# A weight's low parts in six pieces among the first angles, and other banks and another order for the first mix

**Profiler page.** How to read it: one execution, slowest core, us unless ns; L and a number is a source line. 1 busy time by engine, 2 the same in 40 slices (tenths; PEclk the granted TensorE clock), 3 DMA queues, 4 the chain that set the end, 5 groups by cost and what they waited for, 6 DMA issues and landing times.

```text
span 584.3 us, 10102 instructions
## 1 busy us (share of the span) xinstructions
PE 535.9 (92%) x3738; PEld 490.5 (84%) x3738; DVE 397.2 (68%) x598; ACT 347.8 (60%) x576; POOL 225.3 (39%) x196
## 2 busy tenths in 40 slices
PE   1798999999999999989999999999999999999955
PEld 0367777887787788879999999999899998999944
DVE  4889888887888867899218982069950399711860
ACT  7997887776878766747217761256732377612531
POOL 1172243332424152834725722365332355304430
PEclk9899999998999999989999999999999999999987
DMA  9708759272736552010020010120101201001011
GB/s 233 171 17 340 174 177 231 62 185 78 166 97 150 142 180 83 1 41 1 1 73 10 1 40 1 42 81 2 40 1 40 81 0 39 2 1 40 1 41 45
DMA packets 63193, 45.45 MB, mean 78 GB/s; under 512 B 51120, under 2 KB 58032, under 8 KB 62896
## 3 DMA queue, kind: packets, MB, share of 16 engines
q1 hardware_dynamic: 63152, 44.91, 27.0%
HBM read 35.40 MB, written 9.44 MB: 77 GB/s over the span
## 4 chain that ended last, share of the span: by engine, by line
PE 66%; DVE 16%; ACT 7%; issue 7%; POOL 2%; DMA 1%; SPq 0%; DVEq 0%; POOLq 0%; ACTq 0%
PE bank L591 12%; PE bank L592 12%; PE bank L593 12%; PE bank L360 6%; PE bank L372 6%; DVE gate L1501 5%; PE bank L400 4%; PE bank L382 4%; PE bank L405 3%; PE bank L423 2%; PE bank L437 2%; DVE wtrl L1429 2%; PE bank L440 2%; DVE gate L1451 1%; DVE x L1451 1%
## 5 line engine op out<-in xcount | busy, mean ns | idle before, releaser
L1482 DVE TENSOR_TENSOR x<-bank,xt 128x384 f32<-128x384 f32 x24 | 13.4, 558 | 95.5 <-PE bank L593 95.5
L1501 DVE SCALAR_TENSOR_TENSOR gate<-x,cw,gate 128x384 f32<-128x384 f32 x96 | 72.7, 817 | 0.0
L1632 POOL TENSOR_TENSOR kk<-kk,tb 128x384 f32<-128x384 f32 x21 | 25.6, 1219 | 111.8 <-ACT tb L788 111.4
L372 PE MATMUL bank<-qt,kt 96*128 96x128 f32 x384 | 52.4, 280 | 7.5 <-DVE kt L1234 4.2
L372 PEld LDWEIGHTS bank<-qt,kt 96*128 96x128 f32 x384 | 46.7, 191 | 10.3 <-ACT qt L812 3.8
L1669 POOL TENSOR_TENSOR ul<-x,uh 128x384 fp32r<-128x384 f32 x24 | 23.9, 1020 | 78.5 <-ACT uh L1036 78.5
L591 PE MATMUL bank<-wtrh,zch 128*128 128x384 f32 x144 | 48.5, 337 | 1.0 <-DVE im L1445 0.6
L593 PE MATMUL bank<-wtih,zsl 128*128 128x384 f32 x144 | 48.1, 334 | 0.0
L591 PE MATMUL bank<-wtih,zsh 128*128 128x384 f32 x144 | 48.1, 334 | 0.0
L592 PE MATMUL bank<-wtrl,zch 128*128 128x384 f32 x144 | 48.1, 334 | 0.0
L592 PE MATMUL bank<-wtil,zsh 128*128 128x384 f32 x144 | 48.1, 334 | 0.0
(11 more groups left out here) (177 smaller groups left out, 1656.5 us busy)
## 6 DMA issues: line engine op xcount, KB each, us to landing
kk<-k_dram SPq DMA_DIRECT2D x8, 576.0 KB, 5.8
qq<-q_dram SPq DMA_DIRECT2D x8, 576.0 KB, 7.7
vv<-v_dram SPq DMA_DIRECT2D x8, 576.0 KB, 6.4
x_dram<-gate SPq DMA_DIRECT2D x16, 288.0 KB, 4.5
xt<-x_dram SPq DMA_DIRECT2D x4, 1152.0 KB, 5.4
re<-a_re_dram SPq DMA_DIRECT2D x7, 576.0 KB, 4.0
im<-a_im_dram SPq DMA_DIRECT2D x7, 576.0 KB, 5.0
wtr<-w_tr_dram SPq DMA_DIRECT2D x1, 2304.0 KB, 8.8
```

Source lines behind the costliest of these rows:

```text
L372: last = nc.tensor.matmul(bA[j][:, n * P:(n + 1) * P], kt[0:D2, cols], qt[0:D2, c % 2, cols], start=True, stop=True)
L1501: nc.vector.scalar_tensor_tensor(half(gatec, i), x2c[:, m, th * TH + n:th * TH + n + TH], cw[:, m, n:n + 1], half(gatec, i), ALU.mult, ALU ...
```

**Timings so far.**

- time, median of 3: 584.72 us (581.29 to 585.18)
- profiled execution: 586.12 us, span 584.3 us, mean granted clock 0.981
- TensorE busy: 535.9 us, 92% of the span
- VectorE busy: 397.2 us, 68%
- ScalarE busy: 347.8 us, 60%
- GpSimd busy: 225.3 us, 39%
- chain that ended last: TensorE 66%, VectorE 16%, ScalarE 7%, issue 7%, GpSimd 2%
- VectorE's `wtrl`, line 1429, in that chain: 2%

**Reference program.**

```python
# B, H, S, D = 4, 8, 768, 48; C = H * D = 384
def attn(q, k, v, a_re, a_im):                    # complex decay, real and imaginary state
    mag = sqrt(a_re**2 + a_im**2); scale = minimum(mag, 0.999) / (mag + 1e-6)
    for t in range(S):
        S_re, S_im = ar*S_re - ai*S_im + k_t v_t^T, ar*S_im + ai*S_re
        y[t] = q_t @ S_re

def moe(x, w_theta, w_tok_r, w_tok_i, w_ch):      # x: (B, S, C)
    theta = x @ w_theta
    zr, zi = x * cos(theta), x * sin(theta)
    u = x + einsum('ts,bsd->btd', w_tok_r, zr) + einsum('ts,bsd->btd', w_tok_i, zi)
    return u + maximum(u @ w_ch, 0)

def moe2(x, w_val, conv_w, w_out):
    gate = sigmoid(causal_conv5(x, conv_w))
    return (gate * (x @ w_val)) @ w_out
```

**Modification.** VectorE's `low_wtr` subtracts one chunk of 128 rows of the weight at a time, six times in place of twice, and no longer at the end of the attention's last slot but among the `turns`, `zs` and `low_cos` of batch 0, in a new function `first_trig`. ScalarE computes the sines and cosines of chunks 0 and 1 and the high parts of chunk 0 before its last copy of x. The first three angle chunks go to banks 0, 1 and 6 in place of 6, 7 and 0; the wait for all of `xx` stands before the third chunk, no longer before the first. The first mix (`first_mix`) takes all six tiles in each of the chunks 0 to 3, tiles 0 to 2 in the chunks 4 and 5, and at the end tiles 3 to 5 with the chunks 4 and 5; its tile 5 is in bank 3 in place of 6. The mixes of the other batches keep their banks and their order.

```diff
@@ -184,8 +184,8 @@
         bY, bD, bG, bF = banks[4:8]
 
         bXT = banks[6:8]
-        bTheta = [[banks[i] for i in js] for js in ((6, 7, 0, 3, 4, 5), (0, 6, 7, 6, 7, 1))]
-        bMix = [banks[i] for i in (0, 2, 6, 1, 7, 6)]
+        bTheta = [[banks[i] for i in js] for js in ((0, 1, 6, 3, 4, 5), (0, 6, 7, 6, 7, 1))]
+        bMix = [[banks[i] for i in js] for js in ((0, 2, 6, 1, 7, 3), (0, 2, 6, 1, 7, 6))]
         bOut = [banks[i] for i in (1, 2, 0, 3, 4, 5)]
 
 
@@ -319,6 +319,9 @@
 
         def theta_bank(b, c):
             return bTheta[0 if begins(b) else 1][c][:, 0:C]
+
+        def mix_bank(b, i):
+            return bMix[0 if begins(b) else 1][i][:, 0:TH]
 
         def angle_tiles(b, c):
 
@@ -605,13 +608,15 @@
 
             def theta(b, th):
 
-                if th == 0:
+                if th == 0 and not begins(b):
                     pe.wait_ge(xx_done, b * NC + NC)
                 pe.wait_ge(xth_done, b * U + KT * (th + 1))
                 pe.wait_ge(xtl_done, b * U + KT * (th + 1))
                 for c in range(th * CH, (th + 1) * CH):
                     if not later(b):
-                        if c == CH + 1:
+                        if c == CH - 1:
+                            pe.wait_ge(xx_done, NC)
+                        elif c == CH + 1:
                             pe.wait_ge(x_done, B * NC)
                     elif c == 0:
                         pe.wait_ge(gv_done, b * U - U + 1)
@@ -628,7 +633,7 @@
             def mix_step(b, i, c):
 
                 th, m = divmod(i, KT)
-                o = bMix[i][:, 0:TH]
+                o = mix_bank(b, i)
                 rows = slice(c * C + m * P, c * C + (m + 1) * P)
                 cols = slice(th * TH, (th + 1) * TH)
                 three(o, [t[:, rows] for t in z[1]], [t[:, cols] for t in wt_row(0, c)], c == 0, False)
@@ -636,22 +641,38 @@
                 if c == NC - 1:
                     last.then_inc(tok_ps, 1)
 
-            def mix(b, first, pending):
-
-                if first:
-                    pe.wait_ge(tfrac, CH)
-                else:
-                    pe.wait_ge(o_done, b * U - U + KT)
-                    pe.wait_ge(tfrac, b * NC + CH + 1)
+            def z_of(b, c):
+                pe.wait_ge(zh_done, b * 2 * NC + 2 * (c + 1))
+                for zl in zl_done:
+                    pe.wait_ge(zl, b * NC + c + 1)
+
+            def first_mix(b):
+
+                pe.wait_ge(tfrac, CH)
                 for c in range(NC):
-                    if first and c % CP == 0:
-                        pe.wait_ge(wrl_done, c // CP + 1)
+                    pe.wait_ge(wrl_done, c + 1)
+                    if c % CP == 0:
                         pe.wait_ge(wil_done, c // CP + 1)
-                    pe.wait_ge(zh_done, b * 2 * NC + 2 * (c + 1))
-                    for zl in zl_done:
-                        pe.wait_ge(zl, b * NC + c + 1)
-                    for m in range(KT):
-                        mix_step(b, m, c)
+                    z_of(b, c)
+                    for i in range(KT):
+                        mix_step(b, i, c)
+                    if c == 0:
+                        pe.wait_ge(tfrac, CH + 1)
+                    if c < NC - 2:
+                        for i in range(KT, U):
+                            mix_step(b, i, c)
+                for i in range(KT, U):
+                    for c in range(NC - 2, NC):
+                        mix_step(b, i, c)
+
+            def mix(b, pending):
+
+                pe.wait_ge(o_done, b * U - U + KT)
+                pe.wait_ge(tfrac, b * NC + CH + 1)
+                for c in range(NC):
+                    z_of(b, c)
+                    for i in range(KT):
+                        mix_step(b, i, c)
 
                 for i in range(KT, U):
                     if i == KT + 1 and pending:
@@ -698,7 +719,10 @@
 
             def blocks(b0):
                 def batch(b, first, pending, more):
-                    mix(b, first, pending)
+                    if first:
+                        first_mix(b)
+                    else:
+                        mix(b, pending)
                     channels(b, first, more)
                     if more:
                         theta(b + 1, 0)
@@ -946,6 +970,10 @@
                 copy_x(b, c + 1)
                 high_wti(1)
                 high_wtr(1)
+                angle_tables()
+                trig(0, 0)
+                trig(0, 1)
+                high_z(0, 0)
                 copy_x(b, c + 2)
 
             def slot(b, r, stage_b, stage_a):
@@ -1100,8 +1128,13 @@
                         high_x(b0, th)
                         for c in range(th * CH, (th + 1) * CH):
                             copy_xx(b0, c)
-                for th in range(2):
-                    trigs(b0, th)
+                if b0 == 0:
+                    trig(0, 2)
+                    high_z(0, 1)
+                    high_z(0, 2)
+                else:
+                    trigs(b0, 0)
+                trigs(b0, 1)
                 if b0 == 0:
                     act.wait_ge(ws_in, 3 * 16)
                     act.wait_ge(y_ps, B * NC)
@@ -1415,18 +1448,15 @@
                 masks(b, c + 2, 1)
                 tokens_x(4)
                 tokens_x(5)
-                low_wtr(0)
-                low_wtr(1)
 
             def tokens_x(c):
 
                 dve.wait_ge(xt_ps, c + 1)
                 nc.vector.tensor_copy(chunk(xx, c), bXT[c % 2][:, 0:C]).then_inc(xx_done, 1)
 
-            def low_wtr(j):
-                dve.wait_ge(wrh_done, j + 1)
-                rows = slice(j * CP, (j + 1) * CP)
-                nc.vector.tensor_tensor(wtrl[:, rows, :], wtr[:, rows, :], wtrh[:, rows, :].bitcast(F32),
+            def low_wtr(c):
+                dve.wait_ge(wrh_done, c // CP + 1)
+                nc.vector.tensor_tensor(wtrl[:, c, :], wtr[:, c, :], wtrh[:, c, :].bitcast(F32),
                                         ALU.subtract).then_inc(wrl_done, 1)
 
             def turns(b, c):
@@ -1474,12 +1504,39 @@
                 low_cos(b, 4)
                 low_cos(b, 5)
 
+            def first_trig():
+
+                turns(0, 0)
+                turns(0, 1)
+                low_wtr(0)
+                zs(0, 0)
+                turns(0, 2)
+                low_cos(0, 0)
+                zs(0, 1)
+                turns(0, 3)
+                low_cos(0, 1)
+                low_wtr(1)
+                zs(0, 2)
+                low_cos(0, 2)
+                turns(0, 4)
+                turns(0, 5)
+                low_wtr(2)
+                zs(0, 3)
+                low_cos(0, 3)
+                low_wtr(3)
+                zs(0, 4)
+                low_cos(0, 4)
+                low_wtr(4)
+                zs(0, 5)
+                low_cos(0, 5)
+                low_wtr(5)
+
             def u_sums(b):
                 if later(b):
                     dve.wait_ge(o_out[0], b * 16)
                 for i in range(U):
                     dve.wait_ge(tok_ps, b * U + i + 1)
-                    nc.vector.tensor_tensor(x2_half(i), bMix[i][:, 0:TH], half(xt, i), ALU.add).then_inc(u_done, 1)
+                    nc.vector.tensor_tensor(x2_half(i), mix_bank(b, i), half(xt, i), ALU.add).then_inc(u_done, 1)
 
             def x2_sums(b, th, ms=range(KT)):
                 for i in (th * KT + m for m in ms):
@@ -1548,7 +1605,10 @@
                 conv(b, 1, (4,))
 
             def blocks(b0):
-                trig(b0)
+                if b0 == 0:
+                    first_trig()
+                else:
+                    trig(b0)
                 if b0 == 0:
                     dve.wait_ge(wsh_done, 1)
                     nc.vector.tensor_tensor(wsl[:, 0, :], wsm[:, 0, :], wsh[:, 0, :].bitcast(F32),
```

**Estimate beforehand.** The prediction took VectorE to set the pace between attention and the dense part. The mix starting 5.1 us earlier and a 0.3 us stall removed were taken as 5.3 us: 584.7 - 5.3 = 579.4 us, between 576.8 and 582.6.

**Outcome.** Change in run time: -1.0%.

The kernel after takes 578.10 us (median of 8 runs, 576.76 to 579.81); beside it the kernel before took 584.31 us (8 runs, 581.29 to 587.28). The ratio is 0.9897, with a 95% interval of 0.9869 to 0.9924: 1.0% faster, 6.0 us of 584.3 (the two medians are 6.2 us apart). The profiled execution has a span of 576.5 us and a mean granted clock of 0.987.

The account below looks back on a forecast made before the run.

Parts of the forecast that it names:

- Where the early start comes from: From attention to the first mix: second three angle chunks end near 257.7, mix starts near 258.2, 5.1 us earlier.
- The wait for the last copy of x: At the fifth angle chunk, TensorE waits 0.5 us for ScalarE's last copy of x.
- The sum of the gain: Earlier first mix by 5.1 us, 0.3 us stall removed; gain of 5.3 us reaches the end.
- the stall: In the first mix's fourth chunk, a 0.3 us stall goes, since the other three tiles fill the time.
- The clock: Second three angle chunks: full clock assumed in place of 0.73, since the gap before it is gone.
- That the pause ends with the flag: Before the second three angle chunks, TensorE's 2.74 us idle time ends with the flag behind both halves of wtrl.
- The price of the mix order: First mix: a chunk used only every 6.2 us, TensorE should not wait for pieces; 0.3 us stall goes.
- The price of the pieces: VectorE's six wtrl pieces take about 5 us, spread over the first mix, without TensorE waiting.
- The earlier angle products: First three angle chunks: first wait of 1.21 us removed, products start near 246.2, attention outputs end 1.2 us earlier.
- The strongest way to the other side: First wtrl piece stalls beside wtil, last copy of x 3 us or more late, low clock lasts; about 587 us.

**Why the prediction was right, and where one step was mis-sized.**

The forecast was 579.4 us, 5.3 us less than before; measured were 578.1 against 584.3 us, a ratio of 0.9897 [0.9869, 0.9924], 6.0 us. That is 1.03% faster, just on the side of "faster by over 1%", which had the chance of 0.38 against 0.58 for "within 1%"; the interval reaches to both sides of 1%.

The main cause: between the attention and the dense part VectorE made the whole of wtrl, 9.85 us, before it rounded the first angles. TensorE stood still for 2.74 us meanwhile, then ran at a granted clock of 0.57 for 4 us (258 to 262), and the mix could not start before VectorE's first chunk either. Ahead of that TensorE had waited 1.21 us for the last copy into xx, which the new banks avoid. In the kernel after, with wtrl in six pieces among the angles, VectorE begins the angles' rounding 9 us sooner (247.82 in place of 256.82), and the mix starts 5.3 us sooner behind the flag's matmul. The pieces alone gained nothing (584.4 us), since TensorE lost the early start again waiting for later chunks. Either of two further parts of the change was enough to keep most of it: the new order of the first mix (579.4 us), or the new banks together with ScalarE's new order (579.5 us). With all of them the trace shows 49.5 us from the flag's matmul to the channel products behind the mix, in place of 55.5. The change without the pieces was not run; that they are needed is argued from wtrl's place ahead of the rounding.

- **Where the early start comes from: right.** The forecast had the second three angle chunks end at 257.7 and the mix start at 258.2, 5.1 us earlier. It started at 257.84, 5.5 us earlier, 0.2 of which the attention before it had already: 5.3 us for the forecast's 5.1. The wait for the last copy of x was put at 0.5 us and came out at 0.2 (products start at 254.24 and 254.61, 0.37 us apart, where 0.17 is usual).
- **The sum of the gain.** The forecast's own terms, 5.1 us for the start and 0.3 us for the stall, add up to 5.4 and not to the 5.3 it used. Measured were 5.3 us for the start and 0.65 us for a mix of 37.47 in place of 38.12 us.
- **The clock: right, by the trace.** The low clock behind the 2.74 us pause was expected to go with the pause, and the angles ran at 1.00.
- **That the pause ends with the flag: true, but the flag was not the cause.** With the flag alone computed ahead of wtrl the time was 584.9 us against 584.3. The mix started at the same distance, because its first chunk needs VectorE as well; the pause only moved, grew to 4.15 us and took the low clock (0.50 for 4.8 us) with it into the mix. In the kernel before two things were ready at almost the same time, TensorE's last angle product (started at 263.14) and VectorE's first chunk (263.2), and freeing the first alone brought nothing.
- **The price of the mix order: the mis-sized step.** The forecast rightly said that TensorE would not wait for pieces while a chunk lasts it 6.2 us, but it priced the new order at 0.3 us, the one stall that the trace of before showed. With VectorE's pieces alone, and the old order, the mix started 3.7 us earlier and the kernel took 584.4 us: no gain. The third chunk's piece came late, TensorE stood 2.12 us and then ran at 0.78 for 7.8 us. With the new order added, and nothing else, it took 579.4 us. So by the traces the order is worth 4.2 us where the chunks come late, and 1.3 us in the finished kernel (with the old order put back alone 579.5 us). The reason is the rate at which chunks are used and made. In the old order TensorE is done with a chunk in 3.1 us. VectorE makes one every 3.4 us once it has a piece of wtrl in each, and its third piece ends 5.5 us behind the second, as the roundings of two chunks of angles lie between. In the new order TensorE has work for 6.2 us in each of the first four chunks. The row of before hid this, since wtrl was then made already. Even the stall of before was worth more than its 0.33 us of idle time: the products around it start at 272.63, 273.30 and 273.55, 0.92 us for two steps where 0.35 is usual, so 0.57 us were lost.
- **The price of the pieces: somewhat low, and without effect.** The forecast had about 5 us for all six. They took 6.9 us (2.13 us for the first, 0.94 or 0.95 for each of the others), and TensorE waited for none of them.
- **The earlier angle products: right.** With the old banks and the wait for all of xx put back the kernel took 579.2 us; in the trace the 1.21 us wait returned and 0.9 us of it reached the channel products.
- **ScalarE's new order: almost nothing, beside the new order of the mix.** It had no price of its own in the forecast. With the last copy of x put ahead of the first sines again, and without the 1.28 us table load, the kernel took 578.0 us against 578.1 (ratios 0.9901 and 0.9897); in the trace the mix starts 0.4 us later. Under the old order of the mix it may be worth more: there the new banks and ScalarE's order together brought the channel products 4.5 us forward (55.3 to 50.8 us), and no run shows each one's share.
- **The strongest way to the other side didn't come.** The first piece did stall beside GpSimd's wtil: 2.13 us where a piece alone takes 0.94. It ended at 252.57, and the first sines' products came right behind it; ScalarE waited 0.54 us for them, and of that at most the 0.2 us ahead of the fifth angle chunk reached TensorE. The Trainium skill, page "SBUF — State Buffer", section "SBUF: two separate sides", describes a port pair that VectorE and GpSimd share under an exclusive lock: of a GpSimd operation and a VectorE operation with two SBUF inputs, the one that starts first has it for its whole length, if the GpSimd operation reads SBUF. By that, the first piece (from 250.44) would wait for the end of wtil (from 246.56). The trace agrees: wtil ended at 251.74, and 252.57 is 0.83 us behind it, less than the 0.94 us of a piece alone.

**What to carry to other kernels.**

A transition is priced by the rate at which the consumer uses pieces and the rate at which the producer makes them, not by its first wait alone: splitting a long operation brought an earlier start but no time until the consumer's order gave each piece twice as much work, or the pieces came 3.9 us sooner. Two parts of a change can each do the same work, so a part that costs little when it is taken out of the whole is not shown to be worthless by itself. When two waits end together, look at both before moving either. And a pause of TensorE moved elsewhere can take its low clock with it: the pause of 2.12 us cost 3.8 us with the clock of 0.78 over 7.8 us, and that of 4.15 us cost 6.5 us with the clock of 0.50 over 4.8 us, 1.8 and 1.6 times their lengths.

**What the runs showed of the hardware that was not expected.**

The pause that remains near the end, about 2.2 us before the last batch's output products, is the same in both kernels, but the clock behind it is not. Timeline row and stretch of before, then of after (in a stretch: its length in us, busy time and count of TensorE's products, its weight loads, VectorE, ScalarE and GpSimd, then TensorE's granted clock, DMA share and GB/s):

```profile
558.47 0.49 PE L591 MATMUL bank<-wsh,uh 128*128 128x384 f32 x1 [2.22 <-POOL ul L1686]
```

```profile
558.50:562.50 4.00, 4.00 (x14) 4.00 (x15) 4.00 (x9) 0.49 (x1) 0.00 (x0) 0.57 0.00 0
```

```profile
552.25 0.41 PE L594 MATMUL bank<-wsh,uh 128*128 128x384 f32 x1 [2.18 <-POOL ul L1746]
```

```profile
552.30:556.30 4.00, 4.00 (x23) 4.00 (x24) 4.00 (x9) 0.98 (x2) 0.00 (x0) 1.00 0.00 0
```

In 4 us before ran 14 products, after 23. TensorE's next long pause ends in these rows, before and after:

```profile
570.28 0.66 PE L591 MATMUL bank<-wsh,uh 128*128 128x384 f32 x1 [5.30 <-POOL ul L1686]
```

```profile
562.49 0.66 PE L594 MATMUL bank<-wsh,uh 128*128 128x384 f32 x1 [5.29 <-POOL ul L1746]
```

At the first pause the kernel after is 6.2 us ahead, at the second 7.8 us. The 1.6 us between are what nine products take at full clock (0.174 us each), and they are the part of the difference of the profiled spans that does not come from the stretch that was changed. Of the eight traces three show the full clock there (the kernel after, that with only the flag moved, and that with the last copy of x put back ahead of the sines), and five a low one, 0.57 to 0.64 over 4 us. What decides it was not tried. So a difference of one or two microseconds between two spans can lie in such a pause, far from the change, and was read here from distances between fixed points in the trace.
